# Second MLP's first product as 15 tile products in place of 18, with sums mixed by VectorE

## The diff under test

The hidden product of the second MLP is no longer made tile by tile. Two token blocks are taken together, and three hidden tiles, so that a group (a "triple") is a 3x3 matrix of weight tiles times a 3x2 matrix of token tiles. By the plain rule its six hidden tiles take 18 tile products; the change makes them from 15 products of sums of tiles. The sums of weight tiles are made on the chip by VectorE, once per triple, split into high and low parts and kept in DRAM (w2_kept), from which the second and third pass load them. The sums of token tiles are made once per pass. TensorE writes each product into one of two PSUM banks (h_ps0, h_ps1), where some stay and the next one is added to them; four per triple are copied out by ScalarE, and twelve operations of VectorE mix them into the six hidden tiles, which lie in SBUF, partly in the places of used tokens. There are five triples in each of three passes; the sixteenth hidden tile is made by the plain rule, nine matmuls for each of the two blocks. The activation reads the hidden tile from SBUF, once for both operands, and there is no gate by ScalarE. The output products of the second MLP are unchanged in number; they are put between the new products in units of three matmuls, by a fixed table, and the two blocks of a pass use six PSUM banks. Output tiles are staged in x_mid. The first MLP and the attention keep their work; its weights, tokens and attention buffers are laid out so that the new ones can take their place.

```diff
+PRODUCTS = 15
+TRIPLES = FT // 3
+SESSIONS = TRIPLES * PRODUCTS + 2
+PASSES = NBLK // 2
+LATE_TILES = 2 * FT
+RIGHT_SUMS = 13
+MIXED = 12
+COPIED = 4
+HALF_W = 8
...
+UNITS = (1, 1, 1, 1, 1, 1, 1, 1, 1, 2, 1, 2, 1, 2, 1)
+FIRST_UNITS = (1, 0, 1, 0, 1, 1, 1, 1, 1, 1, 1, 1, 1, 1, 1)
...
+            def load_raw(triple, half):
+                if triple == 0:
+                    sp.wait_ge(h_made, STEPS - FT + 1)
+                    sp.wait_ge(range_checked, 2 * TILES)
+                elif triple == 1:
+                    sp.wait_ge(h_made, STEPS)
+                else:
+                    sp.wait_ge(product_made, PRODUCTS * (triple - 2) + (PRODUCTS if half else HALF_W))
+                    sp.wait_ge(w2_stored, 32 * (triple - 1))
+                places = slice(HALF_W, PRODUCTS) if half else slice(0, HALF_W)
+                sp.dma_start(w2[triple % 2][1][:, places, :],
+                             w_in2[triple, :, :].rearrange("p (a b) -> p a b", a=PRODUCTS)[:, places, :]).then_inc(w2_loaded[triple % 2], 16)
...
+            def keep_w(triple):
+                sp.wait_ge(w2_hi, 2 * (triple + 1))
+                sp.wait_ge(w2_lo, 2 * (triple + 1))
+                for n, part in enumerate((0, 2)):
+                    sp.dma_start(w2_kept[triple, n, :, :].rearrange("p (a b) -> p a b", a=PRODUCTS),
+                                 w2[triple % 2][part][:, :, :].bitcast(F32)).then_inc(w2_stored, 16)
+            def load_kept(triple):
+                sp.wait_ge(product_made, PRODUCTS * (triple - 1))
+                sp.wait_ge(w2_stored, 32 * min(triple - 1, TRIPLES))
+                for n, part in enumerate((0, 2)):
+                    sp.dma_start(w2[triple % 2][part][:, :, :].bitcast(F32),
+                                 w2_kept[triple % TRIPLES, n, :, :].rearrange("p (a b) -> p a b", a=PRODUCTS)).then_inc(w2_loaded[triple % 2], 16)
...
+            def w_low2(triple, half):
+                pool.wait_ge(w2_summed, SUMMED * (triple + 1))
+                pool.wait_ge(w2_hi, 2 * triple + half + 1)
+                high, total, low_part = w2[triple % 2]
+                places = slice(HALF_W, PRODUCTS) if half else slice(0, HALF_W)
+                nc.gpsimd.tensor_tensor(low_part[:, places, :], total[:, places, :], high[:, places, :].bitcast(F32),
+                                        ALU.subtract).then_inc(w2_lo, 1)
...
+            def copy_sum(triple, place, dst, freed):
+                act.wait_ge(product_made, PRODUCTS * triple + place)
+                if triple == 0:
+                    act.wait_ge(x2_sum, RIGHT_SUMS)
+                    act.wait_ge(x2_lo, LOW_ORDER.index(10) + 1)
+                past(act, late_act, freed + 1)
+                nc.scalar.activation(dst, late_bank(triple, place), ACT.Copy).then_inc(copied, 1)
...
+            def late_high(q):
+                act.wait_ge(late_act, q + 1)
+                if q >= LATE_BUFS:
+                    act.wait_ge(late_free, q - LATE_BUFS + 1)
+                elif q > 0:
+                    act.wait_ge(g_free, 2 + STEPS - LATE_BUFS + 1 + q)
+                nc.scalar.activation(g_tile(q, 0), h_act[:, q % 2, :], ACT.Copy).then_inc(late_hi, 1)
...
+            def right_sum(d, place):
+                if d:
+                    dve.wait_ge(product_made, PRODUCTS * (TRIPLES * d - 1) + place)
+                else:
+                    dve.wait_ge(h_made, STEPS - FT + X2_FREE[place - 1])
+                    dve.wait_ge(range_checked, 2 * TILES)
...
+                left, right, op = {1: (b(1, 0), b(2, 0), ALU.add), 2: (b(0, 1), b(2, 1), ALU.add),
+                                   3: (total(1), b(1, 1), ALU.subtract), 4: (b(0, 0), total(2), ALU.subtract),
+                                   7: (b(0, 0), b(1, 1), ALU.add), 8: (total(4), b(2, 0), ALU.add),
+                                   9: (b(0, 0), b(1, 0), ALU.add), 11: (b(1, 0), b(1, 1), ALU.subtract),
+                                   12: (b(0, 1), b(1, 1), ALU.add), 13: (total(11), b(2, 0), ALU.add),
+                                   14: (b(0, 0), b(0, 1), ALU.subtract)}[place]
+                nc.vector.tensor_tensor(total(place), left, right, op).then_inc(x2_sum, 1)
+                if place == 13:
+                    dve.wait_ge(x2_sum, RIGHT_SUMS * d + 11)
+                    nc.vector.tensor_tensor(total(13), total(13), b(2, 1), ALU.subtract).then_inc(x2_sum, 1)
...
+            def first_left_sums(triple):
+                before = SUMMED * triple
+                wait_w2(dve, triple)
+                nc.vector.tensor_tensor(left_tiles(triple, 3, 4), left_tiles(triple, 3, 4), left_tiles(triple, 1, 8),
+                                        ALU.subtract).then_inc(w2_summed, 1)
+                nc.vector.tensor_tensor(left_tiles(triple, 6, 7), left_tiles(triple, 6, 7),
+                                        one_tile(triple, 9).unsqueeze(1).broadcast_to([P, 2, P]), ALU.subtract).then_inc(w2_summed, 1)
+                nc.vector.tensor_tensor(one_tile(triple, 5), one_tile(triple, 12), one_tile(triple, 5), ALU.subtract).then_inc(w2_summed, 1)
+                dve.wait_ge(w2_summed, before + 3)
+                nc.vector.tensor_tensor(one_tile(triple, 5), one_tile(triple, 5), one_tile(triple, 1), ALU.add).then_inc(w2_summed, 1)
+                nc.vector.tensor_tensor(one_tile(triple, 6), one_tile(triple, 6), one_tile(triple, 2), ALU.subtract).then_inc(w2_summed, 1)
...
+            def bank_of(triple, place):
+                dve.wait_ge(product_made, PRODUCTS * triple + place)
+                return late_bank(triple, place)
+            def late_activate(q, h):
+                if q < 2:
+                    dve.wait_ge(g_lo, STEPS - 1 + q)
+                else:
+                    dve.wait_ge(late_lo, q - 1)
+                nc.vector.scalar_tensor_tensor(h_act[:, q % 2, :], h, 0.0, h, ALU.max, ALU.mult).then_inc(late_act, 1)
+            def late_rest(triple, which):
+                h, after = {3: (h01, 10), 4: (h11, 11), 5: (h21[triple % 2], 12)}[which]
+                dve.wait_ge(mixed, MIXED * triple + after)
+                late_activate(first_of_triple(triple) + which, h)
+            def late_triple(triple):
+                d, i = divmod(triple, TRIPLES)
+                q, other = first_of_triple(triple), h21[triple % 2]
+                done, copies = MIXED * triple, COPIED * triple
+                if triple:
+                    late_rest(triple - 1, 3)
+                    late_rest(triple - 1, 4)
+                if i == TRIPLES - 1:
+                    late_rest(triple - 1, 5)
+                    dve.wait_ge(left_copied, 2 * d + 1)
+                    late_activate(q - 2, h10)
+                    dve.wait_ge(left_copied, 2 * d + 2)
+                    late_activate(q - 1, h00)
+                if triple == 1:
+                    evacuate(NBLK - 1)
+                    left_over_sum()
+                if i == 0 and d:
+                    right_sum(d, 9)
+                    right_sum(d, 11)
+                dve.wait_ge(copied, copies + 2)
+                nc.vector.tensor_tensor(other, bank_of(triple, 3), other, ALU.add).then_inc(mixed, 1)
+                if i == 0 and d:
+                    right_sum(d, 12)
+                if i == TRIPLES - 1 and d < PASSES - 1:
+                    right_sum(d + 1, 1)
+                    right_sum(d + 1, 2)
+                dve.wait_ge(copied, copies + 1)
+                nc.vector.tensor_tensor(h20, bank_of(triple, 4), h20, ALU.add).then_inc(mixed, 1)
+                if i == 0 and d:
+                    right_sum(d, 13)
+                if i == TRIPLES - 1 and d < PASSES - 1:
+                    right_sum(d + 1, 3)
+                    right_sum(d + 1, 4)
+                    right_sum(d + 1, 5)
+                if triple and i < TRIPLES - 1:
+                    late_rest(triple - 1, 5)
+                if i == 0 and d:
+                    right_sum(d, 14)
+                if 0 < triple < TRIPLES - 1:
+                    first_left_sums(triple + 1)
+                dve.wait_ge(copied, copies + 3)
+                if triple == 0:
+                    dve.wait_ge(x2_lo, PRODUCTS)
+                nc.vector.tensor_tensor(h00, bank_of(triple, 7), h01, ALU.add).then_inc(mixed, 1)
+                dve.wait_ge(copied, copies + 4)
+                nc.vector.tensor_tensor(h11, h10, bank_of(triple, 7), ALU.subtract).then_inc(mixed, 1)
+                if i == TRIPLES - 1 and d < PASSES - 1:
+                    right_sum(d + 1, 7)
+                nc.vector.tensor_tensor(h10, bank_of(triple, 8), h10, ALU.add).then_inc(mixed, 1)
+                if i == TRIPLES - 1 and d < PASSES - 1:
+                    right_sum(d + 1, 8)
+                if triple == 0:
+                    first_left_sums(1)
+                elif triple < TRIPLES - 1:
+                    second_left_sums(triple + 1)
+                dve.wait_ge(mixed, done + 5)
```

(120 more changed lines are left out.)

653 lines of the change are left out of this document (490 added, 163 removed).

## The computation

```python
# q, k, v, alpha: (4, 8, 768, 48), float32
for t in range(S):
    state = alpha[:, :, t, :, None] * state + np.einsum('bhd,bhe->bhde', k[:, :, t], v[:, :, t])
    y[:, :, t] = np.einsum('bhd,bhde->bhe', q[:, :, t], state)
x = y.transpose(0, 2, 1, 3).reshape(3072, 384)
h = x @ w_in                      # first MLP: (3072, 384) @ (384, 2048)
x = (h * np.clip(h + 3.0, 0.0, 6.0) / 6.0) @ w_out
h = x @ w_in2                     # second MLP, the same sizes
r = np.maximum(h, 0.0)
out = (r * r) @ w_out2
```

## Baseline

| | before |
|---|---|
| time, median of 3 runs | 858.87 us |
| span of the profiled execution | 856.8 us |
| TensorE busy | 849.6 us (99%) |
| VectorE busy | 333.2 us (39%) |
| ScalarE busy | 327.5 us (38%) |
| GpSimd busy | 312.4 us (36%) |
| moved by DMA | 51.84 MB, mean 61 GB/s |

### Its profile

One profiled execution on the slowest core, in us unless ns is written; L12 is line 12 of the kernel. 1 busy time (PEld: TensorE's weight loads), 2 busy tenths in 40 slices (PEclk: granted clock), 3 DMA queues, 4 the chain that ended last, 5 costly groups with the idle time before them and its releaser, 6 DMA issues.

```text
span 856.8 us, 15328 instructions
## 1 busy us (share of the span) xinstructions
PE 849.6 (99%) x6315; PEld 704.4 (82%) x6315; DVE 333.2 (39%) x470; ACT 327.5 (38%) x586; POOL 312.4 (36%) x246
## 2 busy tenths in 40 slices
PE   8999999999999999999999999999999999999998
PEld 7888888888888888888888888888888888888886
DVE  8987455564455555422333311212211211211112
ACT  4664433333334333333445423333323333323332
POOL 2655433344433343423333333333333333333332
PEclk9999999999999999999999999999999999999999
DMA  9743232332233332100323001000000000100101
GB/s 349 298 109 96 40 104 79 89 80 71 71 85 96 89 78 74 61 16 5 111 74 111 0 1 38 1 0 27 11 1 8 29 1 0 37 1 1 37 0 39
DMA packets 67639, 51.84 MB, mean 61 GB/s; under 512 B 50800, under 2 KB 57456, under 8 KB 67568
## 3 DMA queue, kind: packets, MB, share of 16 engines
q1 hardware_dynamic: 67568, 50.84, 19.4%
HBM read 40.60 MB, written 8.26 MB: 57 GB/s over the span
## 4 chain that ended last, share of the span: by engine, by line
PE 98%; DVE 1%; DMA 0%; issue 0%; ACT 0%; DVEq 0%
PE h_ps L1074 46%; PE o_ps L1099 46%; PE att_all L967 1%; PE att_all L951 1%; PE att_all L1018 1%; PE att_all L1042 1%; DVE x_mid L715 0%; DVE x_mid L723 0%; DMA x_mid<-att_in 0%; PE o_ps L1004 0%; DVE x_mid L741 0%; PE h_ps L1004 0%; DVE h_gate L763 0%; PE h_ps L929 0%; PE att_all L1004 0%
## 5 line engine op out<-in xcount | busy, mean ns | idle before, releaser
L533 POOL TENSOR_TENSOR g_parts<-h_act,g_parts 128x512 fp32r<-128x512 f32 x192 | 256.8, 1337 | 522.6 <-ACT g_parts L615 522.4
L1099 PE MATMUL o_ps<-g_parts,w_out_hi 128*128 128x512 f32 x1150 | 326.4, 389 | 0.0
L1074 PE MATMUL h_ps<-x_parts,w_in_hi 128*128 128x512 f32 x1152 | 295.4, 392 | 0.0
L1099 PEld LDWEIGHTS o_ps<-g_parts,w_out_hi 128*128 128x128 f32 x1150 | 215.8, 188 | 44.9
L1074 PEld LDWEIGHTS h_ps<-x_parts,w_in_hi 128*128 128x128 f32 x1152 | 214.4, 188 | 45.4
L615 ACT ACTIVATE g_parts<-h_act 128x512 fp32r<-128x512 f32 x192 | 121.3, 632 | 273.4 <-PE o_ps L1099 240.6
L805 DVE SCALAR_TENSOR_TENSOR h_act<-h_ps,h_gate 128x512 f32<-128x512 f32 x96 | 66.3, 691 | 290.5 <-ACT h_gate L610 290.5
L1099 PE MATMUL o_ps<-g_parts,w_out_lo 128*128 128x512 f32 x575 | 165.2, 389 | 0.0
L1074 PE MATMUL h_ps<-x_parts,w_in_lo 128*128 128x512 f32 x576 | 161.8, 389 | 0.0
L1074 PEld LDWEIGHTS h_ps<-x_parts,w_in_lo 128*128 128x128 f32 x576 | 108.1, 188 | 22.6
L1099 PEld LDWEIGHTS o_ps<-g_parts,w_out_lo 128*128 128x128 f32 x575 | 107.9, 188 | 22.4
(11 more groups left out here) (127 smaller groups left out, 381.9 us busy)
## 6 DMA issues: line engine op xcount, KB each, us to landing
inputs<-att_in SPq DMA_DIRECT2D x18, 772.0 KB, 4.6
w_in_raw<-w_in SPq DMA_DIRECT2D x8, 768.0 KB, 7.8
w_out_raw<-w_out SPq DMA_DIRECT2D x8, 768.0 KB, 8.8
result<-inputs SPq DMA_DIRECT2D x17, 256.0 KB, 2.4
inputs<-v_in SPq DMA_DIRECT2D x20, 192.0 KB, 2.8
k_tok<-turned_keys SPq DMA_DIRECT2D x18, 192.0 KB, 2.9
x_mid<-att_in SPq DMA_DIRECT2D x4, 772.0 KB, 8.7
turned_keys<-x_mid SPq DMA_DIRECT2D x36, 64.0 KB, 2.3
```

The lines of the kernel that those rows point to most:

```text
L533: nc.gpsimd.tensor_tensor(g_parts[:, g % 2, 1, :], h_act[:, g % 2, :], g_parts[:, g % 2, 0, :].bitcast(F32), ALU.subtract).then_inc(g_lo, 1)
L1074: last = nc.tensor.matmul(h_ps[g % 2][:, :], w[:, m, cols], x_parts[:, n % 2, part, m, :], start=m == 0 and i == 0, stop=m == KT - 1 and i ...
L1099: return nc.tensor.matmul(o_ps[m][:, :], w[:, f, m * P:(m + 1) * P], g_parts[:, g % 2, part, :], start=f == 0 and w is w_out_hi and part = ...
```

## Timing with the edit

Run time went up by 0.65%.

The changed kernel takes 864.86 us (863.65 to 864.98, four runs) against 858.86 us: a ratio of 1.0065 (95% interval 1.0052 to 1.0077). It is slower by 0.65%, though TensorE has 135 products fewer.

A forecast was written before the change was run, and what follows sets the result against it. TensorE was taken to bound the kernel where the change acts: 858.87 us less 30.6 us for 135 products gives 828.3 us, and with about 3 us of small waits 831.5 us was predicted, between 827.5 and 841.

The forecast's parts named there:

- 135 products fewer, all on the path that sets the end: Second MLP's hidden product: 864 products before, 729 after, so 135 go, all on the path that sets the end.
- A product costs 0.227 us, so 30.6 us go: Second MLP on TensorE: a step of 18 products takes 4.08 us, 0.227 us each; 135 fewer save 30.6 us.
- VectorE's operations take 0.69 us, GpSimd's 1.29: Per triple: VectorE's sums and activations about 0.69 us each, 12.4 us; GpSimd's six subtractions 1.29 us each, 7.7 us.
- Sums and subtractions leave room: Beside a triple's 22.5 us on TensorE: VectorE 12.4, GpSimd 7.7, ScalarE 6.2 us; weight and token sums still leave room.
- Small waits, 3 us in all: TensorE's waits at the h_ps banks, in the first four triples and at the tail, estimated at 3 us in all.
- The strongest way to the other side: VectorE's queue holds each pair of banks up, 2.5 us in each of 15 triples, 37 us: 866 us; chance of slower 0.06.
- the ideal: Whole kernel's time if all 30.6 us of removed products come off 858.87 us, without waits: 828.3 us.

The follow-up runs named there:

- the best version: Changed kernel with paddings putting all operands in one class modulo 512 bytes, activation on ScalarE, later passes' low parts of token sums on VectorE: 836.86 us, ratio 0.974.

## Afterwards

### Why the prediction was wrong

The forecast was 831.5 us; the changed kernel takes 864.86. The main cause is two losses of about equal size, neither of which has to do with the count of products. The first is the layout: tensors lie in SBUF so that TensorE's products follow each other after 231 ns in place of 227. It is worth 12 us: 864.86 us fell to 852.80 us when three paddings alone put all operands at the same place modulo 512 bytes. The second is the activation on VectorE beside GpSimd's subtractions, worth 15 us: 852.80 us fell to 837.76 us when the activation was moved to ScalarE on top. There VectorE's operations with two SBUF operands take about twice as long beside GpSimd's subtractions (1460 ns in the middle against 681), and VectorE's queue waits for GpSimd's; how the 15 us divide between the two stays open. Without both losses the same 15 products for 18 beat the kernel before by 21 us.

- *135 products fewer, all on the path that sets the end.* The count stands. With both causes taken away 858.86 us becomes 837.76, and with the low parts of the token sums moved from GpSimd to VectorE too, 836.86: 22.0 of the 30.6 us.
- *A product costs 0.227 us, so 30.6 us go.* This step failed. The number was read from a layout in which everything that TensorE reads starts at the same place modulo 512 bytes, and was taken for a constant of the engine. The change splits and reorders tensors. All 3,300 or so large matmuls pay for it, also the first MLP's, whose work is the same: a step there takes 4.16 us, not 4.08. In the kernel before addresses alone made 871 us (what hidden and what output products read 32 bytes apart) and 881 us (weights and moving operands 32 bytes apart).
- *VectorE's operations take 0.69 us, GpSimd's 1.29.* This failed as well. The 0.69 us were read from an activation with one operand in PSUM. The new activation reads h from SBUF for both operands, as the sums of tokens do, and its mean is 1033 ns over 89: 681 ns alone, 1460 in the middle while GpSimd works. The sums that mix the products, with one operand in PSUM, kept 0.69.
- *Sums and subtractions leave room.* By busy time they did, and that did not help: the step looked at room and not at who waits for whom. An activation of VectorE may start only when GpSimd has made the low part of the hidden tile two before it, and at a change of pass GpSimd has parts of token sums ahead of that. Just ahead of TensorE's wait of 2.92 us VectorE stood idle for 2.51 us for GpSimd, and its activation then took 1.68 us in place of 0.68. Such waits of VectorE add up to 17.5 us over the second MLP; with the activation on ScalarE there are none, and TensorE's idle time at the two changes of pass fell from 5.4 us each to 1.5 and 1.8 us though GpSimd had the same work. With GpSimd's token parts replaced by short writes (which leaves the low parts out) the stalls went too, 849.50 us. Even counted as one queue the two engines had room over the whole stretch: from product 1 of a pass's last group of 15 products to the end of the next pass's first group the changed kernel took 53.0 us, and GpSimd or a VectorE operation with two SBUF operands was running for 43.1 us of them, less than the 44.9 us that TensorE's products there need (2 x 99 x 0.227, an estimate). So what the trace shows ahead of the stalls is an order of waits, made longer by the slow-down; no run takes the one away and leaves the other.
- *Small waits, 3 us in all.* The term was mis-sized. From 440 to 740 us TensorE was idle for 3.6 + 5.1 + 6.2 = 14.9 us, and at each change of pass about 3.4 us ran at 1.2 GHz in place of 2.4, which costs half of that, an estimated 1.7 us each.
- *The strongest way to the other side was VectorE's queue holding the banks, 2.5 us in every triple, 866 us.* The place was right, VectorE late for a bank. That its 866 us lies near 864.86 is luck: outside the first pass the waits come at the changes of pass and not in every triple (group of 15 products), and they are half of the loss only, 15 us and not 37.

Some 8.6 us are left between 836.9 and the ideal 828.3 us. In the best version's trace 5.2 us of them are waits of TensorE of 0.3 to 0.8 us, in the first group of products, where the two MLPs meet, and about the changes of pass; the other 3 us were not taken apart.

### What to carry to other kernels

The time of a matmul from the trace of one layout holds for that layout: whoever moves, splits or adds SBUF tensors in a kernel that TensorE bounds should compare the distance between starts of matmuls in a stage that was not changed, and keep weights and moving operands at the same place modulo 512 bytes, as the fast layouts here did. Where VectorE and GpSimd work side by side, price VectorE's operations with two SBUF operands by what they take beside GpSimd (here 1.46 us and not 0.68), and look for each wait of the one in-order queue for the other; an operand from PSUM avoids the first, moving the operation to ScalarE avoided both. Busy shares show neither.

### What the runs showed of the hardware that was not expected

- The distance between matmuls of 128x512 (fp32r, new weights each) depends on addresses: 226.7 ns with all operands at the same place modulo 512 bytes, whether 160 or 192; 228.9 with weights and moving operands 64 bytes apart; 233.3 with 32 bytes; 230.4 with two places 32 bytes apart that alternate every nine products. In the changed kernel the pattern of spacings repeats to the nanosecond from step to step. Why it is so stays open: the runs show which layouts pay, not what in the chip makes them. Nor was it tried after how many bytes the places repeat (512 bytes is what the fast layouts have in common, not a proven period). The Trainium skill's page "SBUF — State Buffer", section "Operand start alignment", rules only which starts are legal and says that its runs timed nothing.
- An idle time of TensorE of 2.92 us cost more than itself: half speed for about 3.4 us behind it, and a mean granted clock of 0.97 in the 60 us around. Not each such wait did so. At the second change of pass a wait of 2.97 us ended at 725.1 us and the matmuls behind it kept full speed; the clock fell only at 734 us, behind a further wait of 2.56 us that ended at 732.8 us. In the versions with the activation on ScalarE, whose waits there are under 0.9 us, the clock stayed at 1.00 in these stretches.
- VectorE's operations with two SBUF operands took 1460 ns in the middle beside GpSimd's subtractions and 681 ns alone, and a subtraction of GpSimd beside one (at 584.8 us) 1.76 us in place of 1.29. With one operand in PSUM VectorE kept 0.69 us beside them, and beside GpSimd's fills, which only write, two SBUF operands cost nothing (679 to 689 ns).
- GpSimd's fills of 128x64 took 152 ns each, but eight in a row only 0.72 us: they overlap, so cutting an operation in pieces is a poor way to hold an engine busy.
